# Fused attention, gated convolution and feed-forward on one core: w_2 split in the first tile only and kept in DRAM, probabilities transposed by TensorE, and a new plan of steps

### What is the reference?

```python
def _attn_ref(q, k, v, mem_k, mem_v):          # B, H, S, D = 4, 8, 768, 64; 8 memory keys
    chunk, left_ctx, right_ctx = (32, 16, 8)   # a chunk of 32 queries sees 16 + 32 + 8 + 8 = 64 keys
    for c in range(nc):
        ...
        scores = scale * np.matmul(q_c, k_full.transpose(0, 1, 3, 2))
        scores = scores - np.max(scores, axis=-1, keepdims=True)
        a = np.exp(scores)
        a = a / (np.sum(a, axis=-1, keepdims=True) + 1e-09)
        out[:, :, c_start:c_end] = np.matmul(a, v_full)

def _moe_ref(x, w_val, conv_w, w_out):         # x: 4 x 768 x 512, w_val and w_out: 512 x 512
    for k in range(K):                         # 5 taps along the sequence
        gate_pre += conv_w[k][None, None, :] * xp[:, k:k + S, :]
    gate = 1.0 / (1.0 + np.exp(-gate_pre))
    val = x @ w_val
    return gate * val @ w_out

def _moe2_ref(x, g_ln, w_ch1, w_ch2):          # w_ch1: 512 x 2048, w_ch2: 2048 x 512
    xn = (x - mu) / np.sqrt(var + 1e-06) * g_ln
    ch = np.maximum(xn @ w_ch1, 0.0) @ w_ch2
    return x + ch
```

### Which lines change?

- w_2 is loaded and split in tile 0 only. The two halves of each piece (128 x 2 x 512) are stored to an internal DRAM tensor `w2_kept`, and the later tiles load them from there into four slots instead of two, with no rounding and no subtraction.
- The probabilities of a unit are transposed by TensorE, four 128 x 128 transposes into a PSUM bank, and ScalarE copies the bank to SBUF. VectorE's eight 32-row transposes per unit and the zeroed tile are gone. The product with v goes chunk by chunk (64 keys x 32 queries), with v laid out for it by the host.
- The steps of a tile are planned anew: bursts at steps 0, 3 and 10, one convolution block of full width at each of the steps 4 to 7, its sigmoid one step later and its value block two steps later, and the projection at steps 11 to 13. The convolution is no longer done in two column ranges.
- The opening is ordered anew: three units' q, k and v are in flight at once, in borrowed places, the convolution accumulates in PSUM, and projection matmuls run block by block as the gated blocks come. More pieces of the weights' low halves are taken on VectorE. The pieces of w_1 are loaded and split by the plan `W1_AT`.

```diff
...
-BURST = {0: 0, 5: 1, 10: 2}
-INV_AT = {1: 0, 6: 1, 11: 2}
-PT_AT = {2: 0, 7: 1, 12: 2}
-CONV_A = {1: [0], 3: [1, 2], 4: [3]}
-CONV_B = {5: [0, 1], 6: [2, 3]}
-SIGMOID = {6: [0, 1], 7: [2, 3]}
-VAL_AT = {6: 0, 7: 1, 8: 2, 9: 3}
-Y_AT = {11: 0, 12: 1, 13: 2}
-MOMENTS = {12: 0, 13: 1, 14: 2}
-NORM_AT = {13: [0], 14: [1, 2]}
-COLS = [slice(0, 2 * P), slice(2 * P, TILE)]
-
-
-def build(nc, q_t, k_t, v_w, w_val, w_out, w_1, w_2, conv_t, g_t, ident_in, out):
+LO_ON_DVE = {2, 3, *range(2 * KB, PIECES)}
+
+
+def bursts(t):
+    b = SUB * (t + 1)
+    return {0: (3, 4), 2: (4, 5), 4: (5, 6), 11: (6, 7)} if t == 0 else {
+        0: (b + 1, b + 2), 3: (b + 2, b + 3), 10: (b + 3, b + 4)}
+
+
+def inverses_at(t):
+    b = SUB * (t + 1)
+    return {1: 4, 3: 5, 5: 6, 12: 7} if t == 0 else {1: b + 2, 4: b + 3, 11: b + 4}
+
+
+def transposes_at(t):
+    b = SUB * (t + 1)
+    return {1: 4, 3: 5, 9: 6, 14: 7} if t == 0 else {2: b + 2, 8: b + 3, 13: b + 4}
+
+
+def conv_at(t):
+    return {5 + j: j for j in range(KB)} if t == 0 else {4 + j: j for j in range(KB)}
+
+
+def sigmoid_at(t):
+    return {s + 1: j for s, j in conv_at(t).items()}
+
+
+def val_at(t):
+    return {s + 2: j for s, j in conv_at(t).items()}
+
+
+def project_at(t):
+    return {12 + s: s for s in range(SUB)} if t == 0 else {11 + s: s for s in range(SUB)}
+
+
+def norm_at(t):
+    return {s + 1: sub for s, sub in project_at(t).items()}
+
+
+
+W1_AT = {0: 2, 2: 2, 4: 2, 6: 1, 7: 1, 8: 1, 9: 1, 10: 1, 11: 1}
+assert EARLY + sum(W1_AT.values()) == PIECES
+
+
+def build(nc, q_t, k_t, v_w, w_val, w_out, w_1, w_2, conv_t, g_t, ident_in, w2_kept, out):
...
-        w2 = [sb(f"w2_{r}", [P, 2, DM], F32R) for r in range(2)]
-        w2_raw = [sb(f"w2_raw_{r}", [P, DM]) for r in range(RING)]
+        w2 = [sb(f"w2_{r}", [P, 2, DM], F32R) for r in range(RING)]
+        stage = sb("stage", [P, RING, DM])
 
         qs = [sb(f"q_{r}", [P, HH, P]) for r in range(2)]
         ks = [sb(f"k_{r}", [P, HH, 2 * PAIR]) for r in range(2)]
-        vs = [sb(f"v_{r}", [PAIR, 2, H, D]) for r in range(2)]
+        vs = [sb(f"v_{r}", [P, 2 * H * D]) for r in range(2)]
         probs = [sb(f"probs_{r}", [P, H, WIN]) for r in range(2)]
-        probs_t = sb("probs_t", [PAIR, 2, H, 2 * CHUNK])
+        probs_t = [sb(f"probs_t_{r}", [P, DM]) for r in range(2)]
...
+        def down_wait(eng, J):
+
+            t, j = divmod(J, NB)
+            if j == NB - 1:
+                eng.wait_ge(acc_done, SUB * (t + 1))
+            else:
+                eng.wait_ge(ch2_done, (NB - 1) * t + j + 1)
...
+            def load_w2_raw(J):
+                if J < NB:
+                    if J >= RING:
+                        sp.wait_ge(w2_lo_done, J - RING + 1)
+                    else:
+                        lo_wait(sp, max(n for n in range(EARLY) if stage_of(n) == SUB + J))
+                    sp.dma_start(stage[:, J % RING, :], w_2[J * P:(J + 1) * P, :]).then_inc(w2_raw_in[J % RING], 16)
+
+            def keep_w2(J):
+                sp.wait_ge(w2_lo_done, J + 1)
+                sp.dma_start(w2_kept[J], w2[J % RING][:].bitcast(F32)).then_inc(w2_out[J % RING], 16)
 
             def load_w2(J):
-                if J >= NT * NB:
-                    return
-                if J >= RING:
-                    sp.wait_ge(w2_lo_done, J - RING + 1)
-                else:
-                    last = max(n for n in range(EARLY) if stage_of(n) == SUB + J)
-                    if last >= 2 * KB:
-                        sp.wait_ge(w1_lo_done, last - 2 * KB + 1)
-                    else:
-                        sp.wait_ge(wvo_lo_done, last + 1)
-                j = J % NB
-                sp.dma_start(w2_raw[J % RING][:], w_2[j * P:(j + 1) * P, :]).then_inc(w2_in[J % RING], 16)
+                if NB <= J < NT * NB:
+                    down_wait(sp, J - RING)
+
+                    sp.wait_ge(w2_out[J % RING], 16 * NB // RING)
+                    sp.dma_start(w2[J % RING][:].bitcast(F32), w2_kept[J % NB]).then_inc(w2_in[J % RING], 16)
...
+                        load_w2_raw(s + RING - 1 if s > 0 else NB)
+                        if s > 0:
+                            keep_w2(s - 1)
+                        for _ in range(W1_AT.get(s, 0)):
+                            if w1_next < PIECES:
+                                load_piece(w1_next)
+                                w1_next += 1
...
+            def transpose_probs(U):
+                if U >= UNITS:
+                    return
+                pe.wait_ge(norm_done, U + 1)
+                if U == 0:
+                    pe.wait_ge(ident_here, 16)
+                if U == SUB:
+                    pe.wait_ge(gate_done, KB)
+                for i in range(HH):
+                    cols = slice(i * P, (i + 1) * P)
+                    last = pe.transpose(pt_bank(U)[:, cols],
+                                        probs[U % 2][:].rearrange("p h k -> p (h k)")[:, cols], ident[:])
+                last.then_inc(ptr_done, 1)
...
-                for cp in range(2):
-                    for h in range(H):
-                        part, col = D * (h % 2), P * (h // 2) + 2 * CHUNK * cp
-                        last = pe.matmul(m1[part:part + D, col:col + 2 * CHUNK], vs[U % 2][:, cp, h, :],
-                                         probs_t[:, cp, h, :], start=True, stop=True)
+                if U == 1:
+                    pe.wait_ge(sub_done, 2)
+                if U >= SUB:
+                    pe.wait_ge(xraw_done, U)
+                if g == 0:
+                    wait(pe, h_done, KB * n)
+                for c in range(CPU):
+                    for i in range(HH):
+                        for part in (slice(0, D), slice(D, P)):
+                            cols = slice(i * P + c * CHUNK, i * P + (c + 1) * CHUNK)
+                            last = pe.matmul(pv_bank(U)[part, cols], v_of(U)[part, c, i, :],
+                                             probs_t[U % 2][part, cols], start=True, stop=True)
                 last.then_inc(pv_done, 1)
...
+            def project_part(s, k):
+
+                if s == 0:
+                    pe.wait_ge(hlo_done, k + 1)
+                    lo_wait(pe, KB + k)
+                if k == 0:
+                    pe.wait_ge(pt_done, s + 1)
+                rows = slice(s * P, (s + 1) * P)
+                last = three(y_bank(0, s), (h_hi[:, k, rows], h_lo[:, k, rows]), [w[:, k, :] for w in wo],
+                             k == 0, k == KB - 1)
+                if k == KB - 1:
+                    last.then_inc(y_done, 1)
...
             def down(t, j):
                 J = NB * t + j
                 pe.wait_ge(hidlo_done, J + 1)
-                pe.wait_ge(w2_lo_done, J + 1)
-                if j == 0:
-                    wait(pe, acc_free, SUB * t)
-                w = w2[j % 2]
+                if t == 0:
+                    pe.wait_ge(w2_lo_done, J + 1)
+                else:
+                    pe.wait_ge(w2_in[J % RING], 16 * ((J - NB) // RING + 1))
+                w = w2[J % RING]
...
 
             qk(0)
             qk(1)
             qk(2)
+            transpose_probs(0)
             pv(0)
+            transpose_probs(1)
+            transpose_probs(2)
             pv(1)
             pv(2)
             for j in range(KB):
                 val(0, j)
+            for s in range(SUB):
+                project_part(s, 0)
             qk(3)
-            for s in range(SUB):
-                project(0, s)
-            pv(3)
-            qk(4)
+            for k in range(1, KB):
+                for s in range(SUB):
+                    project_part(s, k)
+            transpose_probs(3)
             for s in range(SUB):
                 transpose_xn(0, s)
             for t in range(NT):
                 n = t + 1
                 for s in range(NB):
                     up(t, s)
-                    if s in BURST:
-                        pv(SUB * n + 1 + BURST[s])
-                        qk(SUB * n + 2 + BURST[s])
+                    if s in bursts(t):
+                        early, late = bursts(t)[s]
+                        pv(early)
+                        qk(late)
                     if n < NT:
-                        if s in VAL_AT:
-                            val(n, VAL_AT[s])
-                        if s in Y_AT:
-                            project(n, Y_AT[s])
+                        if s in val_at(t):
+                            val(n, val_at(t)[s])
+                        if s in project_at(t):
+                            project(n, project_at(t)[s])
                         if s == NB - 1:
                             for sub in range(SUB):
                                 transpose_xn(n, sub)
                     if s > 0:
                         down(t, s - 1)
+                    if s in transposes_at(t):
+                        transpose_probs(transposes_at(t)[s])
...
             def split_w2_hi(J):
-                act.wait_ge(w2_in[J % RING], 16 * (J // RING + 1))
```

(137 more changed lines are left out.)

342 lines of the change are left out of this document (193 added, 149 removed).

### What does the profiler show before the change?

How to read it: one execution, slowest core, us unless ns; L and a number is a source line. 1 busy time by engine, 2 the same in 40 slices (tenths; PEclk the granted TensorE clock), 3 DMA queues, 4 the chain that set the end, 5 groups by cost and what they waited for, 6 DMA issues and landing times.

```text
span 843.3 us, 14162 instructions
## 1 busy us (share of the span) xinstructions
PE 762.6 (90%) x5760; PEld 680.1 (81%) x5760; DVE 469.9 (56%) x953; ACT 271.9 (32%) x520; POOL 284.9 (34%) x245
## 2 busy tenths in 40 slices
PE   2566879999799997999899997999989998999997
PEld 2455769888698887888788886989878887988996
DVE  5977784558724686257834488245863468113111
ACT  2342343423432432333323233323333233322221
POOL 2632233334332433333333243323333242422332
PEclk9977898999899998999989998999989999999999
DMA  7423632224222431214313232123302121112221
GB/s 244 124 67 103 185 98 91 88 77 113 88 66 59 135 104 34 93 38 140 99 37 89 76 114 88 38 88 124 115 26 70 38 89 51 38 50 88 63 63 38
DMA packets 35441, 72.31 MB, mean 86 GB/s; under 512 B 4272, under 2 KB 4400, under 8 KB 35376
## 3 DMA queue, kind: packets, MB, share of 16 engines
q1 hardware_dynamic: 35376, 71.40, 27.7%
HBM read 65.09 MB, written 6.29 MB: 85 GB/s over the span
## 4 chain that ended last, share of the span: by engine, by line
PE 62%; DVE 28%; issue 4%; ACT 3%; POOL 1%; DMA 1%; POOLq 0%; SPq 0%; DVEq 0%; ACTq 0%
DVE gate_xn L629 15%; PE acc L275 8%; PE acc L276 8%; PE acc L277 8%; PE z L275 7%; PE z L277 7%; PE z L276 7%; PE m L275 5%; PE m L277 4%; PE m L276 4%; DVE probs_t L594 4%; DVE hid_lo L662 2%; ACT gate_xn L455 2%; PE m L306 2%; PE scores L288 1%
## 5 line engine op out<-in xcount | busy, mean ns | idle before, releaser
L755 POOL TENSOR_TENSOR w<-w_raw,w 128x512 fp32r<-128x512 f32 x128 | 168.5, 1316 | 385.4 <-ACT w L429 385.4
L662 DVE SCALAR_TENSOR_TENSOR hid_lo<-z,hid_hi 128x384 fp32r<-128x384 f32 x128 | 71.2, 556 | 279.9 <-ACT hid_hi L484 279.6
L275 PE MATMUL z<-xt_hi,w_hi 128*128 128x384 f32 x512 | 175.9, 344 | 8.0 <-DVE xt_lo L657 5.0
L277 PE MATMUL z<-xt_hi,w_lo 128*128 128x384 f32 x512 | 174.2, 340 | 0.0
L276 PE MATMUL z<-xt_lo,w_hi 128*128 128x384 f32 x512 | 174.1, 340 | 0.0
L484 ACT ACTIVATE hid_hi<-z 128x384 fp32r<-128x384 f32 x128 | 62.5, 488 | 340.7 <-PE z L277 340.5
L275 PE MATMUL acc<-w,hid_hi 128*128 128x512 f32 x384 | 156.0, 406 | 0.9 <-POOL w L755 0.5
L629 DVE SCALAR_TENSOR_TENSOR gate_xn<-x_raw,conv,gate_xn 128x256 f32<-128x256 f32 (+1 forms) x256 | 142.2, 564 | 20.6 <-ACT gate_xn L455 13.8
L277 PE MATMUL acc<-w,hid_lo 128*128 128x512 f32 x384 | 152.9, 398 | 0.0
L276 PE MATMUL acc<-w,hid_hi 128*128 128x512 f32 x384 | 152.9, 398 | 0.0
L275 PEld LDWEIGHTS z<-xt_hi,w_hi 128*128 128x128 f32 x512 | 97.8, 191 | 14.9 <-DVE xt_lo L657 5.2
(11 more groups left out here) (93 smaller groups left out, 834.7 us busy)
## 6 DMA issues: line engine op xcount, KB each, us to landing
w_raw<-in_w SPq DMA_DIRECT2D x130, 256.0 KB, 2.6
k<-in_k_t SPq DMA_DIRECT2D x24, 384.0 KB, 4.8
v<-in_v_w SPq DMA_DIRECT2D x24, 384.0 KB, 4.6
q<-in_q_t SPq DMA_DIRECT2D x24, 256.0 KB, 4.4
out_y<-y SPq DMA_DIRECT2D x24, 256.0 KB, 2.2
y<-in_w SPq DMA_DIRECT2D x14, 256.0 KB, 3.4
y<-in_w_val SPq DMA_DIRECT2D x3, 256.0 KB, 6.0
w_raw<-in_w_out SPq DMA_DIRECT2D x3, 256.0 KB, 8.9
```

The costliest lines, as they stand in the source:

```text
L275: pe.matmul(dst, sh, mh, start=first, stop=False)
L277: return pe.matmul(dst, sl, mh, start=False, stop=last)
L662: dve.scalar_tensor_tensor(hid_lo[j % 2][:], z[:, j % 2, 0:TILE], 0.0, hid_hi[j % 2][:].bitcast(F32), ALU.max, ALU.subtract).then_inc(hidl ...
L755: pool.tensor_tensor(w2[J % 2][:, 1, :], w2_raw[J % RING][:], w2[J % 2][:, 0, :].bitcast(F32), ALU.subtract).then_inc(w2_lo_done, 1)
```

### How long did it take before?

| | before |
|---|---|
| median of three runs | 845.5 us (844.15 to 846.01) |
| the profiled execution | 845.08 us |
| span of its profile | 843.3 us |
| mean granted TensorE clock | 0.959 of full speed |
| TensorE (PE) busy | 762.6 us, 90% |
| TensorE weight loads (PEld) | 680.1 us, 81% |
| VectorE (DVE) busy | 469.9 us, 56% |
| GpSimd (POOL) busy | 284.9 us, 34% |
| ScalarE (ACT) busy | 271.9 us, 32% |
| HBM read, written | 65.09 MB, 6.29 MB |

### Did it help?

New time over old: 0.9505, so faster.

| | before | after |
|---|---|---|
| median | 844.83 us (843.91 to 846.01, four runs) | 802.15 us (801.69 to 806.15, four runs) |
| ratio to before | | 0.9505, 95% interval 0.9471 to 0.9538 |
| span of the profile | 843.3 us | 799.9 us |
| mean granted clock | 0.959 | 0.998 |
| PE / DVE / ACT / POOL busy | 762.6 / 469.9 / 271.9 / 284.9 us | 774.7 / 329.9 / 222.6 / 133.8 us |

The account below looks back on a forecast made before the run. The prediction took TensorE to bound the kernel, busy 762.6 of 843.3 us. It summed 845.5 - 40 (gap) - 17 (opening) + 3 (w_2) = 791 us, with 787 us likeliest and a range of 767 to 811 us.

Parts of the forecast that it names:

- The gap in each tile: Middle of each tile: TensorE loses some 7.5 us waiting and in low clock, 52 us over seven; 40 us expected back.
- the removed VectorE transposes: On VectorE: the change takes 192 transposes away, 83.4 us in all or 10.4 us a tile.
- ScalarE's and GpSimd's split of w_2: In seven tiles: ScalarE and GpSimd lose the split of w_2; both were taken to be off the path.
- TensorE's new work: On TensorE: 96 transposes add 12.5 us; products with v, same matmul number, half the columns, return about as much; counted 0.
- The 787 us: Whole kernel: the likeliest case, a little below the 791 us sum, as more of the gap may close.
- The opening: Before the first up matmul at 74.7 us: transposes, longer convolution and late projection; 17 us gain estimated for all.
- the 24 VectorE transposes of units 0 to 2: In the opening: they stand in series ahead of the first up matmul, 10.4 us by their mean.
- The w_2 traffic: Tile 0 loads, splits and stores w_2, and the reload doubles the w_2 bytes; 3 us of cost.
- late reloads: Stores and reloads late in one queue: 3 us at each of 16 tile 0 steps, later clock drops; about 859 us.

### Why was the prediction right?

- **The result.** The terms were summed to 791 us and 787 us was forecast, with 767 to 811 us as the range; the kernel took 802.15 us, against 844.83 us before. The way and the range held, the gain was 42.7 us where 58 us were forecast.
- **The main cause** is the new order of work: the plan of steps in the tiles, and the order of the opening. With these alone (and four slots for w_2), w_2 split in every tile and the probabilities transposed by VectorE as before, the kernel took 795.93 us against 844.61 us for the kernel before, measured along with it. So they give 48.7 us; the other two parts together bring the whole change back to 802.15 us. By the profiles, 9.0 us of it lie ahead of the first matmul of the feed-forward part (the first up matmul) and 39.1 us behind it.
- **The gap in each tile: right.** The prediction held that TensorE loses about 7.5 us a tile, 4 us waiting for the gated block and 3.4 us of pace in the low clock behind it, and that three quarters or more come back. In tiles 1 to 5 the idle time fell from 23.9 to 1.4 us and the granted clock rose from 0.97 to 1.00. The low clock had cost 3.0 us a tile: TensorE was busy 470.9 us over these tiles, and 455.9 us with the same matmuls at 1.00, when only the kept w_2 was added to the kernel before. The timelines of ScalarE and VectorE in the kernel before show how the gap arose:

```profile
412.06 1.26 ACT L455 ACTIVATE gate_xn<-x_raw,conv 128x128 f32<-128x128 f32 x4
```

```profile
413.46 3.86 DVE L629 SCALAR_TENSOR_TENSOR gate_xn<-x_raw,conv,gate_xn 128x128 f32<-128x128 f32 x8 [1.97 <-ACT gate_xn L455]
...
418.74 3.55 DVE L629 SCALAR_TENSOR_TENSOR gate_xn<-x_raw,conv,gate_xn 128x128 f32<-128x128 f32 x8
422.21 0.55 DVE L635 TENSOR_TENSOR gate_xn<-gate_xn,m 128x384 f32<-128x384 f32 x1
```

  VectorE first waits for the first taps, and then the narrow convolutions of four blocks stand in its program ahead of the product of block 0 (`L635`). TensorE, which had the value block ready and needs the bank back, waits for that product and resumes at 422.8 us. In the new plan one block is convolved per step, and the product of block 0 follows the taps of block 2 at once and starts 2.6 us ahead of TensorE's next value block at 391.65 us:

```profile
386.55 2.57 DVE L812 SCALAR_TENSOR_TENSOR gate_xn<-x_raw,conv,gate_xn 128x384 f32<-128x384 f32 x4
389.04 0.55 DVE L818 TENSOR_TENSOR gate_xn<-gate_xn,m 128x384 f32<-128x384 f32 x1
```

- **Which part closed it: not one alone.** The prediction named the removed VectorE transposes beside the plan and took ScalarE's and GpSimd's split of w_2 to be off the path. The removed transposes were not needed: with VectorE transposes put back into the new plan a middle tile took 91.6 us with 0.5 us of waiting, and 91.6 us with the w_2 split put back too. The split of w_2 did stand on the path of the old plan: the kept w_2 alone, on the old plan, gave 808.21 us against 844.61 us, since the wait shrank to 1.3 us a tile and the clock stayed at 1.00. That is a second way to most of the same gain. On the new plan there was no gap left for it, and splitting w_2 in every tile took 804.23 us, not told apart from 802.15 us. The gains do not add.
- **Why less GpSimd work helps the old plan.** A 256-wide tap on VectorE took 699 ns beside GpSimd's subtractions for w_2 and 561 ns with them gone. Three groups of taps lead up to the product of block 0. In the kernel before they took 5.04, 3.03 and 3.86 us, and with only the kept w_2 added 4.00, 2.04 and 2.94 us:

```profile
400.65 5.04 DVE L629 SCALAR_TENSOR_TENSOR gate_xn<-x_raw,conv,gate_xn 128x256 f32<-128x256 f32 x8
406.07 3.03 DVE L629 SCALAR_TENSOR_TENSOR gate_xn<-x_raw,conv,gate_xn 128x256 f32<-128x256 f32 x4
```

```profile
387.26 4.00 DVE L653 SCALAR_TENSOR_TENSOR gate_xn<-x_raw,conv,gate_xn 128x256 f32<-128x256 f32 x8
391.64 2.04 DVE L653 SCALAR_TENSOR_TENSOR gate_xn<-x_raw,conv,gate_xn 128x256 f32<-128x256 f32 x4
398.73 2.94 DVE L653 SCALAR_TENSOR_TENSOR gate_xn<-x_raw,conv,gate_xn 128x128 f32<-128x128 f32 x8 [1.97 <-ACT gate_xn L478]
```

  Together that is 2.95 us less, about what the wait lost. VectorE's wait for ScalarE's first taps is 1.97 us in both. `hid_lo`, a VectorE instruction of the same kind with one of its two inputs in PSUM, took 556 and 557 ns. The Trainium skill, page "SBUF — State Buffer", section "SBUF: two separate sides", says that VectorE and GpSimd share one pair of ports under an exclusive lock, which a VectorE operation with two SBUF inputs takes against a GpSimd operation that reads SBUF. The tap has two SBUF inputs, and the trace agrees in direction; the lock itself is not seen in it.
- **TensorE's new work: the step that failed.** The prediction took the products with v as the same number of matmuls with half the columns, saving as much as the 96 transposes cost, and so counted 0. But the edit makes 32 matmuls of a unit's 16 (768 records became 1536, two for each matmul), and half the columns did not make one cheaper. The product of a unit took 1.08 us until the next matmuls started (32 records of 64 columns), and then 1.98 us (64 records of 32 columns):

```profile
384.46 1.15 PE L306 MATMUL m<-probs_t,v 96*64 96x64 f32 x32
385.54 0.86 PE L288 MATMUL scores<-k,q 64*32 64x64 f32 x64
```

```profile
369.95 2.06 PE L429 MATMUL m<-probs_t,v 64*64 64x32 f32 x64
371.93 0.86 PE L393 MATMUL scores<-k,q 64*32 64x64 f32 x64
```

  In a middle tile that is 2.7 us more. The transposes add 1.8 us, 0.15 us each where 0.13 us were counted. With VectorE transposes and the old product put back, TensorE was busy 91.07 us in a middle tile instead of 95.1, and the tile was 3.5 us shorter. From the first up matmul to the end that kernel took 727.4 us and the kernel after 743.4 us: the term that was put at 0 cost 16.0 us there. The other terms were close. The gap was put at 40 us, and the new order gave 39.1 us in the tiles; the opening was put at 17 us and gave 18.2 us; w_2 was counted as 3 us of cost and cost nothing that these runs can tell. So the 16.0 us are the whole miss of 11 us on the sum of 791 us and more: what w_2 did not cost and the opening gave beyond its term took some of it back. The 787 us lay another 4 us lower, in the hope that more of the gap would close.
- **The opening: right in size, wrong in its parts.** 17 us were forecast and 18.2 us came (first up matmul at 56.5 instead of 74.7 us). The prediction put 10.4 us of it on the 24 VectorE transposes of units 0 to 2. Measured in the new order, these are worth 3.8 us: the first up matmul starts at 65.7 us with all transposes on VectorE and at 61.9 us with those of units 0 to 2 on TensorE. Another 5.4 us come with unit 3: on VectorE its transposes and the wait for its probabilities stand ahead of the first tile's moments (the means and variances for the normalization), which then begin 4.7 us later. The other 9.0 us come from the rest of the new order (65.7 against 74.7 us). Moving the transposes thus gained 9.2 us in the opening and cost 16.0 us behind it, 7.1 us on the whole (795.04 us with VectorE transposes throughout).
- **The w_2 traffic: no cost on TensorE's path.** 3 us were counted, and late reloads were the strongest way to a slower kernel. The mean DMA rate went from 86 to 142 GB/s, and no wait of TensorE for w_2 is in the list of the kernel after. Tile 0, with the stores, was 4.5 us shorter; with the kept w_2 alone added to the kernel before it took 105.3 us against 105.2 us.
- **Left open.** With TensorE transposes in the opening only, the kernel took 791.41 us, the shortest of these, though its tile 0 was 3.7 us longer than that of the kernel after. How unit 3 is best placed there was not tried. Nor was the new plan of the tiles run with the old opening, so the 48.7 us are split between the two by the stretches of the profiles only. Four slots for w_2 instead of two were in every variant and were not tried alone; the longest wait of TensorE for w_2 in the kernel before was 0.5 us. Whether the smaller product is dear for the number of its matmuls or for their shape was not tried either.

### What carries over to other kernels?

Look for the instruction that the full engine waits for, and then for what stands ahead of it in its own engine's program: moving it ahead of work that nobody waits for can be worth as much as taking work away. When one engine is full, price what is moved onto it by the number of instructions as well as by the moving columns, and check that the engine relieved was on the path at all: here 10.4 us a tile taken off VectorE bought nothing in the middle tiles, and the work put on TensorE made each of them 3.5 us longer. Two remedies for one gap did not add here; try each alone before keeping both.

### What did the runs show of the hardware?

- A short wait cost no clock, a longer one did. With one wait of at most 1.5 us in a tile, as the kept w_2 alone left it on the old plan, TensorE kept its upper level, a granted clock of 1.00 over tiles 1 to 5. After a wait of 4.0 us, in the kernel before, two stretches of 5 us showed 0.68 and 0.64, that is, a large part at the lower of its two levels (1.2 instead of 2.4 GHz). Less idle time thus gave almost twice its own length: in a middle tile it fell from 4.6 to 1.5 us, and the tile went from 98.8 to 92.8 us.
- Halving the moving columns of a small fp32 matmul saved almost nothing: 1.08 / 32 = 34 ns a record with 64 columns and 96 rows, 1.98 / 64 = 31 ns with 32 columns and 64 rows.
- A 256-wide tap on VectorE, with both tensor inputs in SBUF, took 699 ns on average beside GpSimd's subtractions and 561 ns with them gone; `hid_lo`, with one input in PSUM, took 557 and 556 ns.
